# Attention and two mixtures of experts on one core: projection in fp32 on four 64 by 64 tiles, written-out batches, split down products

**Profile.** How to read it: one execution, slowest core, us unless ns; L and a number is a source line. 1 busy time by engine, 2 the same in 40 slices (tenths; PEclk the granted TensorE clock), 3 DMA queues, 4 the chain that set the end, 5 groups by cost and what they waited for, 6 DMA issues and landing times. The chain is left out here.

```text
span 948.3 us, 20573 instructions
## 1 busy us (share of the span) xinstructions
PE 914.5 (96%) x6916; PEld 827.0 (87%) x6917; DVE 484.6 (51%) x1165; ACT 361.6 (38%) x575; POOL 124.9 (13%) x168
## 2 busy tenths in 40 slices
PE   5999889999999999999999999999999999999994
PEld 4999889989999999999999999999888888888883
DVE  4777757765343742734543564374474524345421
ACT  3676737683233132123122223212343423344320
POOL 6770000000000010010001001001132122122220
PEclk8999989999999999999999999999999999999998
DMA  9965343103310020010010002001523314543310
GB/s 226 215 181 119 86 93 94 58 36 106 90 56 23 1 68 1 0 67 0 0 54 13 0 0 67 1 1 35 200 69 138 120 43 153 190 133 132 125 46 21
DMA packets 87082, 72.53 MB, mean 76 GB/s; under 512 B 66011, under 2 KB 66271, under 8 KB 87016
## 3 DMA queue, kind: packets, MB, share of 16 engines
q1 hardware_dynamic: 81800, 54.79, 20.6%
q0 software_dynamic: 5216, 16.84, 5.6%
HBM read 126.52 MB, written 14.82 MB: 149 GB/s over the span
## 5 line engine op out<-in xcount | busy, mean ns | idle before, releaser
L1293 ACT ACTIVATE silu<-psG 128x384 f32<-128x384 f32 x72 | 35.4, 492 | 259.5 <-PE psV L1073 259.5
L1440 DVE TENSOR_TENSOR hid<-psV,silu 128x384 f32<-128x384 f32 x72 | 40.1, 557 | 175.4 <-ACT silu L1293 175.4
L1073 PE MATMUL psG<-xT_hi,first_chunks 128*128 128x384 f32 x576 | 124.8, 338 | 0.1
L1073 PEld LDWEIGHTS psG<-xT_hi,first_chunks 128*128 128x128 f32 x576 | 103.0, 188 | 5.0 <-issue 0.2
L1073 PE MATMUL psV<-xT_hi,last_chunks 128*128 128x384 f32 x432 | 98.8, 337 | 0.0
L1089 PE MATMUL psO<-wo_hi,hT_hi 128*128 128x512 f32 x216 | 85.3, 395 | 0.0
L1089 PE MATMUL psO<-wo_hi,hT_lo 128*128 128x512 f32 x216 | 85.3, 395 | 0.0
L1089 PE MATMUL psO<-wo_lo,hT_hi 128*128 128x512 f32 x216 | 84.7, 392 | 0.0
L1073 PEld LDWEIGHTS psV<-xT_hi,last_chunks 128*128 128x128 f32 x432 | 77.9, 188 | 0.0
L987 POOL DMA_INDIRECT token_list<-token_i,slot_i x18 | 17.6, 976 | 433.5 <-DVE slot_i L1492 429.8
L1442 DVE TENSOR_TENSOR hT_lo<-hid,hT_hi 128x384 fp32r<-128x384 f32 x72 | 40.2, 559 | 51.4 <-ACT hT_hi L1300 51.4
(11 more groups left out here) (240 smaller groups left out, 1893.2 us busy)
## 6 DMA issues: line engine op xcount, KB each, us to landing
raw_weights<-in_moe_w_dram SPq DMA_DIRECT2D x42, 2048.0 KB
routed_rows<-x SPq DMA_DIRECT2D x6, 774.0 KB, 4.4
row_tile<-attn_rows SPq DMA_DIRECT2D x6, 768.0 KB, 5.4
k_nat<-in_k_dram SPq DMA_DIRECT2D x16, 256.0 KB, 4.3
v_one<-in_v_dram SPq DMA_DIRECT2D x16, 256.0 KB, 4.9
q_nat<-in_q_dram SPq DMA_DIRECT2D x16, 256.0 KB, 4.0
attn_rows<-x_out SPq DMA_DIRECT2D x16, 256.0 KB, 2.2
stage<-in_moe_w_gate_dram POOLq DMA_DIRECT2D x8, 384.0 KB, 5.2
```

Source lines behind the costliest of these rows:

```text
L1073: mm = nc.tensor.matmul(bank[:, 0:BLK], w[k][:, f * P:(f + 1) * P], x[:, k, :], start=(n == 0), stop=(n == PARTS * KT - 1))
L1293: nc.scalar.activation(silu[:, f % 2, :], psG[f % 2][:, 0:BLK], ACT.Silu).then_inc(silu_done, 1)
L1440: nc.vector.tensor_tensor(hid[:, f % 2, :], psV[f % 2][:, 0:BLK], silu[:, f % 2, :], ALU.mult).then_inc(hid_done, 1)
```

**Starting point.**

| what | value |
|---|---|
| time, median of 3 (lowest, highest) | 950.85 us (950.01, 951.85) |
| the profiled execution's own time | 950.07 us |
| its span | 948.3 us |
| mean granted TensorE clock | 0.988 |
| TensorE busy | 914.5 us (96%) |
| TensorE weight loads | 827.0 us (87%) |
| VectorE busy | 484.6 us (51%) |
| ScalarE busy | 361.6 us (38%) |
| GpSimd busy | 124.9 us (13%) |

**Task.**

```python
# q, k, v: (4, 8, 576, 64); w_phi: (64, 128), all fp32
def phi(x):
    proj = np.einsum('bhsd,df->bhsf', x, w_phi)
    proj = proj - np.max(np.abs(proj), axis=-1, keepdims=True)
    return np.concatenate([np.exp(proj), np.exp(-proj)], axis=-1)
q_p, k_p = phi(q), phi(k)
kv = np.einsum('bhsf,bhsd->bhfd', k_p, v)
z = np.sum(k_p, axis=2)
num = np.einsum('bhsf,bhfd->bhsd', q_p, kv)
den = np.einsum('bhsf,bhf->bhs', q_p, z)[..., None] + 1e-06
x = (num / den)                       # -> (2304, 512) rows
# dense block: rms norm, silu(xn @ w_gate) * (xn @ w_val) @ w_out, 1536 wide
# expert block: top-1 of 8 experts; out = gate * (relu(x @ w1[e]) @ w2[e]), 1024 wide
```

**Change tried.** The projection no longer splits its operands: one fp32 copy `featT`, the fp32 weight twice, once on each half of the partitions, and for each pair of heads four products of 64 by 64 (two halves of the contraction rows, one head each, into two different banks; two halves of the output rows). The subtraction waits for its `phi` buffer once for both banks. TensorE's batches are written out; the other engines keep their loop. The first three raw transposes of batch 0 use other banks, the first loads and the first iterations are reordered, `down` is cut in two halves with `transpose_h` between them and `psY` has two banks, the router's logits use two column halves, and GpSimd gets drains around `list_tokens`.

```diff
-                featT_hi, featT_lo, w_blk, w_hi, w_lo
+                featT = sb(actx, "featT", [P, 2, HH, P])
+                w_two = sb(actx, "w_two", [P, FEAT])
...
+                def raw_bank(b, u):
+                    return psKV[u - 1] if first_batch(b) and 1 <= u <= 2 else psT
+                def proj_bank(b, u, n):
+                    return psX[:, n] if first_batch(b) and u == 1 else psP[n]
...
                 def attention_sync(sp):
                     load_k(sp, 0, 0)
+                    load_k(sp, 0, 1)
                     for r in range(2):
-                        sp.dma_start(w_blk[r * D:(r + 1) * D, r, :], w_phi[:, :]).then_inc(wphi_in, 16)
+                        sp.dma_start(w_two[r * D:(r + 1) * D, :], w_phi[:, :]).then_inc(wphi_in, 16)
...
+                    pool.wait_ge(k_in[2], 16)
...
                     def project(b, u):
-                        in_bank = pairs(u) // 2
-                        pe.wait_ge(t_rest, b * NU + u + 1)
+                        pe.wait_ge(t_evac, b * NU + u + 1)
+                        if not (first_batch(b) and u < 2):
+                            pe.wait_ge(sub_done, 2 if first_batch(b) and u == 2 else (b * NU + u) * 2)
                         for hp in range(pairs(u)):
-                            bank, place = hp // in_bank, hp % in_bank
-                            if place == 0 and not (first_batch(b) and u == 0):
-                                pe.wait_ge(sub_done, (b * NU + u) * 2 - 1 + bank)
-                            for i, (x, w) in enumerate(((featT_hi, w_hi), (featT_hi, w_lo), (featT_lo, w_hi))):
-                                mm = nc.tensor.matmul(psP[bank][:, place * 256:place * 256 + 256],
-                                                      x[:, u % 2, hp, :], w[:, :, :].rearrange("p a f -> p (a f)"),
-                                                      start=(i == 0), stop=(i == 2))
-                            if place == in_bank - 1:
-                                mm.then_inc(p_done, 1)
+                            for part in column_halves(P):
+                                for r in range(2):
+                                    own = slice(r * D, (r + 1) * D)
+                                    mm = nc.tensor.matmul(proj_bank(b, u, r)[part, hp * FEAT:(hp + 1) * FEAT], featT[own, u % 2, hp, part], w_two[own, :],
+                                                          start=True, stop=True)
+                                    if hp == pairs(u) - 1 and part.stop == P:
+                                        mm.then_inc(p_done, 1)
...
                         for u in range(NU):
                             j = u % NJ
+                            if first_batch(b) and u == 1:
+                                sum_kv(b, j)
+                                project(b, u + 2)
+                                transpose_raw(b, u + 4)
+                                continue
...
-                    batch(0, 1)
-                    with pe.Fori(1, B - 1) as b:
-                        batch(b, b + 1)
-                    batch(B - 1, None)
+                    for b in range(B):
+                        batch(b, b + 1 if b + 1 < B else None)
...
                 def attention_vector(dve, evac_x):
-                    def raw_rest(b, u):
-                        dve.wait_ge(t_evac, b * NU + u + 1)
-                        nc.vector.tensor_tensor(featT_lo[...], psT[:, 0:pairs(u) * P],
-                                                featT_hi[...], ALU.subtract).then_inc(t_rest, 1)
...
                         elif u < NJ + 2:
-                            dve.wait_ge(kv_done, (b * NJ + u - 2) * 2 + (2 if is_tail(u - 2) else half + 1))
+                            dve.wait_ge(kv_done, (b * NJ + u - 2) * 2 + (1 if is_tail(u) else 2))
...
                     def subtract(b, u):
                         n = pairs(u)
                         for hb in range(2):
-                            phi_free(b, u, hb)
+                            if hb == 0:
+                                phi_free(b, u)
                             dve.wait_ge(mx_done, (b * NU + u) * 2 + hb + 1)
-                            nc.vector.tensor_tensor(phi[:, u % 2, n * hb:n * hb + n, 0, :],
-                                                    psP[hb][:, 0:n * FEAT].rearrange("p (h f) -> p h f", h=n),
+                            nc.vector.tensor_tensor(phi[:, u % 2, hb:2 * n:2, 0, :],
+                                                    proj_bank(b, u, hb)[:, 0:n * FEAT].rearrange("p (h f) -> p h f", h=n),
...
-        def down(s):
+        def down(s, r, n):
-            pe.wait_ge(ht_lo, s * 2 + 2)
+            pe.wait_ge(ht_lo, s * 2 + n + 1)
...
-            down(s - 1)
+            down(s - 1, 1 - r, 0)
             transpose_h(s)
+            down(s - 1, 1 - r, 1)
```

More of the change, by code:

```diff
@@ L160, in attention_moe_program @@
                 wphi_in = sem("wphi_in")
-                cleared = sem("cleared")
                 ones_set = sem("ones_set")
                 t_done = sem("t_done")
-                t_evac, t_rest = sem("t_evac"), sem("t_rest")
-                w_parts = sem("w_parts")
+                t_evac = sem("t_evac")
                 p_done = sem("p_done")
@@ L237, in attention_sync @@
                     load_k(sp, 0, 0)
+                    load_k(sp, 0, 1)
                     for r in range(2):
-                        sp.dma_start(w_blk[r * D:(r + 1) * D, r, :], w_phi[:, :]).then_inc(wphi_in, 16)
[L240 to L244, removed]
+                        sp.dma_start(w_two[r * D:(r + 1) * D, :], w_phi[:, :]).then_inc(wphi_in, 16)
+                    load_k(sp, 0, 2)
+                    load_k(sp, 0, 3)
+                    load_v(sp, 0, 0)
+                    load_v(sp, 0, 1)
+                    load_k(sp, 0, TAIL)
+                    for j in range(2, NJ):
+                        load_v(sp, 0, j)
+                        load_q(sp, 0, j - 2)
+                    for j in range(NJ - 2, NJ):
                         load_q(sp, 0, j)
@@ L317, in transpose_raw @@
                         pe.wait_ge(arrived[j], arrivals(j, b))
-                        if not (first_batch(b) and u == 0):
-                            pe.wait_ge(t_rest, b * NU + u)
+                        if first_batch(b) and u == 3:
+                            pe.wait_ge(t_evac, 1)
+                        elif not (first_batch(b) and u < 3):
+                            pe.wait_ge(t_evac, b * NU + u)
                         for hp in range(pairs(u)):
-                            last = nc.tensor.transpose(psT[:, hp * P:(hp + 1) * P],
+                            last = nc.tensor.transpose(raw_bank(b, u)[:, hp * P:(hp + 1) * P],
                                                        src[:, j, 2 * hp:2 * hp + 2, :].rearrange("p h d -> p (h d)"), ident[:, :])
@@ L433, in batch @@
                             if following is None and u == NU - 1:
-                                pe.wait_ge(t_rest, B * NU)
+                                pe.wait_ge(t_evac, B * NU)
                                 pe.wait_ge(sub_done, B * NU * 2)
@@ L442, in attention_tensor @@
                     pe.wait_ge(const_ready, 1)
-                    transpose_raw(0, 0)
-                    transpose_raw(0, 1)
-                    pe.wait_ge(w_parts, 2)
+                    for u in range(3):
+                        transpose_raw(0, u)
+                    pe.wait_ge(wphi_in, 32)
                     project(0, 0)
-                    transpose_raw(0, 2)
                     project(0, 1)
                     transpose_raw(0, 3)
-                    batch(0, 1)
-                    with pe.Fori(1, B - 1) as b:
-                        batch(b, b + 1)
-                    batch(B - 1, None)
+                    for b in range(B):
+                        batch(b, b + 1 if b + 1 < B else None)
                 def attention_scalar(act, evac_x):
@@ L460, in evac_raw @@
                             act.wait_ge(p_done, (b * NU + u - 1) * 2)
-                        nc.scalar.copy(featT_hi[:, u % 2, 0:pairs(u), :].rearrange("p h s -> p (h s)"),
-                                       psT[:, 0:pairs(u) * P]).then_inc(t_evac, 1)
+                        nc.scalar.copy(featT[:, u % 2, 0:pairs(u), :].rearrange("p h s -> p (h s)"),
+                                       raw_bank(b, u)[:, 0:pairs(u) * P]).then_inc(t_evac, 1)
                     def exps(b, u):
@@ L509, in batch @@
                                 evac_x(0, k)
[L511 to L515, removed]
+                    for u in range(3):
+                        evac_raw(0, u)
                     exps(0, 0)
-                    evac_raw(0, 2)
                     evac_raw(0, 3)
@@ L524, in attention_vector @@
                 def attention_vector(dve, evac_x):
-                    nc.vector.memset(w_blk[0:D, 1, :], 0.0)
-                    nc.vector.memset(w_blk[D:P, 0, :], 0.0).then_inc(cleared, 1)
                     for a in range(HALVES):
```

(63 more changed lines are left out.)

**Effect.** Run time went down by 2.3%.

| what | before | after |
|---|---|---|
| time, median of 4 | 950.93 us | 929.33 us (927.93 to 929.64) |
| ratio, 95% interval | | 0.977 (0.9753 to 0.9787) |
| the profiled execution's own time | 950.07 us | 929.20 us |
| its span | 948.3 us | 927.1 us |
| mean granted TensorE clock | 0.988 | 0.995 |

The kernel is faster by 21.6 us, 2.3%. The prediction said 938 us with a range that began at 928.

A forecast was written before the change was run, and what follows sets the result against it. Attention, the first quarter of the span, was taken as bound by TensorE. The sum was 950.85 - 3.4 (key and query tiles) - 6.8 (written-out batches) - 1.9 (split down products) - 0.75 (start) = 938 us, range 928 to 948.

The forecast's parts named there:

- The projection is faster because the row halves of the array overlap: Attention on TensorE: 32 records of 128 columns at 33 ns each, about 1.05 us against 1.61 us for a full projection.
- Key tiles give it back: Attention key tiles: first subtraction waits for all sums of two tiles earlier; cycle 4.65 us against 4.03.
- Key and query tiles together gain 0.85 us a batch: Attention: net of query savings and key-tile losses, about -0.85 us a batch, -3.4 us in all.
- the key tile in which the projection is that of the short tail: Attention: the one key tile a batch expected to gain, 0.45 us, while the other four lose.
- Written-out batches remove two loop boundaries: TensorE's attention batches: 4.9 us saved per boundary, VectorE's and ScalarE's remaining loops cost 1.5 us each; 6.8 in the sum.
- The split down products hide the last wait of 1.86 us: Expert part: the last wait, 1.86 us, hides behind half a down product; 1.9 us in the sum.
- The start saves about 1 us: Start of the kernel: about 1 us saved without the splitting of the weights; 0.75 us in the sum.
- The strongest way to slower: Attention: row halves do not overlap, projection 2 us, key cycle 5.6, kernel near 970 us; slower overall given 0.11.

**Why the prediction was right, and where its sum was not.**

The time fell from 950.93 to 929.33 us. The forecast was 938 us with a range of 928 to 948, so the time lies inside it, by 1.3 us. The direction and most of the parts that act were right, but the forecast gain, 12.9 us, is 8.7 us short of the 21.6 measured, and that the range held owes something to luck: two gains were left out or put far too low, and one that was counted did not come.

The main cause of the outcome is not the fp32 projection on four tiles, but four other parts of the change. They are TensorE's batches written out (7.6 us by themselves, 950.34 to 942.74), GpSimd's drains (6.1 us by themselves, 950.34 to 944.27), the new order, loads and banks at the start (4.5 us: taking them back from the kernel after gives 933.82 instead of 929.33) and the split down products (2.9 us by themselves, 950.34 to 947.43). The first, second and fourth together would bring 950.34 to 933.8 us. The kernel that has these, the projection and the router's split logits, with the old start, took 933.82. So the projection is worth about nothing in these times. They are sums of separate gains and can't tell it from 3 us either way, and the router's part, 0.8 us in the traces, was never run alone. By the traces the projection gains 0.36 us a batch.

- The projection is faster because the row halves of the array overlap: right. It was put at 1.05 us and takes 1.03 where it took 1.61: 32 records of 128 columns, 32 ns each, where the key-value sums, records of 65 columns on two column tiles, take 33 ns each. The Trainium skill, in "TensorEngine Tiling (Array Packing)", section "Theoretical Speedup", gives up to twofold for a dimension of at most 64; the trace agrees, since four tiles pass 128 columns in the time in which two pass 65.
- Key tiles give it back, as the first subtraction now waits for all sums of two tiles earlier: right, and sized well. The tile was put at 4.65 us and takes 4.60 where it took 4.03. Letting the sums take first the heads that the first subtraction overwrites brought it to 4.00 us and the kernel to 923.57 us, 5.8 below. The same page of the Trainium skill, in "PSUM Bottleneck", says that tiling speeds up TensorE but not the evacuation of PSUM, which may become the bottleneck after a fourfold speedup. The trace agrees in that VectorE's four passes still take 2.6 us a tile. But they were not the limit here: with the other order of heads the same four passes fit into 4.00 us, and the waits for the subtraction fell from 15.3 to 8.0 us.
- Key and query tiles together gain 0.85 us a batch: too much, it is 0.36. Part of it is a slip in the sum: its own terms, 2.3 us for the query tiles, 0.45 for one key tile, less three times 0.62 and 0.2 for the other four, make 0.69. The term that was most off is the key tile in which the projection is that of the short tail; it was put at a gain of 0.45 us and gained 0.23 (3.43 to 3.20). The query tiles gained 2.17 us a batch instead of 2.3. They do so unevenly: between the start of a full projection and the next transposes 1.52 us became 1.03, and the run of twelve transposes behind it grew from 1.31 to 1.37, so 0.43 us is saved in most.
- Written-out batches remove two loop boundaries of 4.9 us, less 1.5 us each for the loops that stay: the net of 6.8 us was close to the 7.6 measured, but the way to it was wrong on both counts, and that they nearly cancel is luck. Only one boundary costs anything, the jump back from the first pass to the second. From the tail sums of one batch to those of the next it was 55.47 us there, and 47.56 at the way into the loop and out of it. The jump has two idle stretches, of 2.61 and 2.83 us, a projection's single product apart, with a low clock behind them. With only TensorE's batches written out this distance fell to 47.57 us, so the loops that VectorE and ScalarE keep cost nothing.
- The split down products hide the last wait of 1.86 us: right. The wait is gone, and the part alone gained 2.9 us (2.3 to 4.5), of which the trace shows 0.9 in the experts; the rest was not placed.
- The start saves about 1 us, 0.75 in the sum: wrong, it saves 4.5. The prediction counted only the splitting of the weights. With the old order, loads and banks put back, the third projection starts at 16.9 us instead of 12.7. That three raw tiles and two projections no longer share banks and wait for each other is the likely reason, but the earlier loads came with it, and the two were not tested apart.
- GpSimd's drains had no term: the largest omission, 6.1 us. The kernel before ended in a drain of 6.28 us with all engines idle and all queues empty. It could have been seen ahead of the change, as the 9 us between the end of the last output transfer's issue, at 939.25 us, and the end of the span, at 948.3.
- The strongest way to slower, row halves that do not overlap and a projection of 2 us, did not occur: the projection took 1.03 us.

One effect was in no theory. With the projection and the written-out batches alone the kernel took 946.20 us, 3.5 slower than without the projection, although its attention was 1.6 us ahead. TensorE waited 3.7 us for the first rows of the experts, whose fetch was issued 0.57 us behind a 2 MB load of weights, where it had been 1.5 us ahead. In the kernel after this wait is 0.24 us: there the rows are issued at 656.90 and the weights at 657.35 us. That this order is the cause is read from the traces and was not tested.

**What to carry to other kernels.**

When a change makes one engine's step shorter, write down the ring of waits that goes through it: here projection, sums, subtraction, and the saving came out only after the subtraction waited for just the heads that it overwrites. Look past the last busy instruction: a closing gap of several microseconds is time like any other, and drains placed earlier, where they held up no other engine, took 6.1 us off it. And measure the parts of a bundled change one by one, since the part that names it may be the one that pays nothing.

**What the runs showed of the hardware that was not expected.**

- GpSimd's closing drain took 6.28 us in all four kernels without drains of their own, to the nanosecond the same, and 0.22 us in the four with them. What it works off is not seen in the traces.
- TensorE's jump back in a loop of a whole batch cost two idle stretches of 2.61 and 2.83 us, with one projection product between them. The granted clock was at 0.63 on the mean from 118 to 126 us in the kernel before, that is, mostly at 1.2 GHz, after those stretches. The way into the loop and out of it cost nothing, and the jumps of VectorE and ScalarE were hidden. Near each stretch the DMA records have one instruction block of 16 KB, begun at 116.12 and at 119.61 us; whether TensorE waited for these was not tested.
- Behind a projection on 64 by 64 tiles the run of twelve transposes on the full array took 1.37 us where it took 1.31 behind the old one, and nothing else of the changeover can be seen.
- A fetch of rows that was issued 0.57 us behind a 2 MB load, where it had been 1.5 us ahead, went together with 3.7 us of waiting and a granted clock of 0.86 behind it, in a kernel whose runs spread over 5.8 us. Cause and effect were not separated.
